# A first unit of 256 tokens among the bias rounds, then four units of 512 rows

## The edit

The last 64 rows of every sequence are taken together as unit 0, of 256 tokens. The attention of these rows (16 tiles of 128 rows, each with the 64 rows of two sequences) is placed between the bias rounds from the ninth on; the block of the bias that it needs is computed and stored first. Its scores, transposes and output run unsplit, on single operands. Units 1 to 4 are the first 512 rows of one sequence each: each head has four tiles of 128 rows, and the dense matmuls and the output matmuls of attention have 512 columns. Unit 0's dense matmuls have 256 columns. Tiles of fewer than 128 rows are gone. The rings of probability and bias tiles go from 6 and 4 to 4 and 3, the staging buffers of the second layer's weights from 3 to 2. During unit 0's dense work the transposed tiles go to two banks of PSUM by turns, and later to one. The second dense layer keeps its six steps of 384 tokens.

The core of the diff; the last lines are those of TensorE's order.

```diff
-T1 = S // 2
-UNITS = 2 * B
-QT, SHORT = 192, 96
+T1 = S
+UNITS = B
+HALF = S // 2
 JC = (S + P - 1) // P
 KEY0 = [min(c * P, S - P) for c in range(JC)]
 FULL = S // P
-HALF = S - FULL * P
-TOK = 384
-PARTS = B * S // TOK
+TOK = FULL * P
+REST = S - TOK
+NREST = B * REST
+PARTS = 1 + B
 T2 = 384
 V2 = B * S // T2
 OT = T2 // P
 W1C, W2C = (KC + KC) * P, (2 * KC + KC) * P
+QT = REST
 RT = S // QT
-GQ = 12
+GQ = 4
 ROWSTEP = QT // 4
 TABC = (RT - 1) * QT + ROWSTEP - 1
 TABN = S + TABC
-W2_STAGES = 3
-EV = 6
-PR, BR = 6, 4
+EARLY = S + ROWSTEP
+W2_STAGES = 2
+EV = 3
+PR, BR = 4, 3
 BIG = 3.0e38
 EPS = 1e-9
 
-Head = namedtuple("Head", "n unit h seq row0 col0 nt rows tile0")
...
+Head = namedtuple("Head", "n unit h seq")
+HEADS = [Head(i, 1 + i // H, i % H, i // H) for i in range(B * H)]
 NH = len(HEADS)
...
+NT = FULL
+
+PAIRS = 2
+RTILES = H * PAIRS
+TILES = RTILES + NH * NT
+NBIAS = H + NH * NT
+
+
+def width(u):
+    return NREST if u == 0 else TOK
+
+
+def tile_of(hd, t):
+    return RTILES + hd.n * NT + t
+
+
+def bias_of_tile(tile):
+    return tile // PAIRS if tile < RTILES else H + tile - RTILES
+
+
+def last_tile_with(bias):
+    return PAIRS * bias + PAIRS - 1 if bias < H else RTILES + bias - H
+
+
+
+STORES = [B] + [1] * B
+Y_SUM = [16 * sum(STORES[:u]) for u in range(PARTS + 1)]
+
+
+NQUAD = RT * GQ
+BLOCKS = [RT - 1] + list(range(RT - 1))
+BEFORE = 8
+STEP_ROUNDS = [2] * 14 + [0] * 2
...
+            load_rest_q()
+            load_rest_k(0)
+            load_rest_v(0)
+            load_rest_k(1)
+            store_bias(0)
+            load_rest_v(1)
+            rows_stored(1)
+            for i in range(BR):
+                load_bias(i)
+            load_k(0)
+            load_q(0)
+            store_bias(1)
+            done = 2
+            w1_early = iter(range(4))
+            for k in range(RTILES):
+                h = k // 2
+                while done < RT and GQ * (done + 1) <= step_first[k + 1]:
+                    store_bias(done)
+                    done += 1
+                if k % 2:
+                    if h + 2 < H:
+                        load_rest_k(h + 2)
+                    if h + BR < H:
+                        load_bias(h + BR)
+                    if h >= 1 and h + 1 < H:
+                        load_rest_v(h + 1)
+                if k >= 6 and k % 2 == 0:
+                    for c in islice(w1_early, 1):
+                        load_w1(c)
+            for i in range(H, H + BR):
+                rows_stored(1 + 2 * (i - H + 1))
+                load_bias(i)
+            load_k(1)
+            load_q(1)
+            rows_stored(RT)
...
+            def rest_step(k):
+                first = step_first[k]
+                for i in range(STEP_ROUNDS[k]):
+                    if first + i + 1 < NQUAD:
+                        features(first + i + 1)
+                    if i == 0:
+                        exp_tile(k)
+                    evacuate(first + i)
+                    if i == 0 and k >= 1:
+                        rest_copy(k - 1)
+                if k >= 3 and k % 2:
+                    rest_x((k - 3) // 2)
...
+            def rest_step(k):
+                first = step_first[k]
+                score(k)
+                for i in range(STEP_ROUNDS[k]):
+                    if first + i + 1 < NQUAD:
+                        features(first + i + 1)
+                    if i == 0:
+                        inverse(k)
+                if k >= 2 and k % 2 == 0:
+                    rest_ends((k - 2) // 2)
+                if k >= 3 and k % 2:
+                    rest_x((k - 3) // 2)
...
+            def rest_scores(k):
+                h, p = k // PAIRS, k % PAIRS
+                if k == 0:
+                    eng.wait_ge(p_rq, 1)
+                if p == 0:
+                    eng.wait_ge(d_rk[h % 2], 32 * (h // 2 + 1))
+                wait(eng, v_score, k)
+                for a in range(2):
+                    part = slice(64 * a, 64 * a + 64)
+                    for i in range(2):
+                        mm = eng.matmul(rest_bank[64 * i:64 * i + 64, a, 0:HALF], rest_q[part, 2 * i + p, h, :],
+                                        rest_k[h % 2][part, 2 * i + p, :], start=True, stop=True)
+                mm.then_inc(e_score, 1)
+
+            def rest_transposed(k):
+                eng.wait_ge(p_norm, k + 1)
+                wait(eng, ra_pt, k)
+                for c in range(FULL):
+                    mm = eng.transpose(ps_pt[:, c * P:(c + 1) * P], prob[:, k % PR, c * P:(c + 1) * P], ident[:, :])
+                mm.then_inc(e_pt, 1)
+
+            def rest_transposed_ends(h):
+                wait(eng, ra_x, h)
+                wait(eng, rv_x, h)
+                if h == 0:
+                    eng.wait_ge(v_psi, 1)
+                for p in range(PAIRS):
+                    mm = eng.transpose(ps_h[:, p * P:(p + 1) * P], prob[:, (PAIRS * h + p) % PR, S - P:S], ident[:, :])
+                mm.then_inc(re_end, 1)
+
+            def rest_output(h):
+                eng.wait_ge(ra_pt, PAIRS * (h + 1))
+                eng.wait_ge(rv_end, h + 1)
+                eng.wait_ge(d_rv[h % 2], 16 * (h // 2 + 1))
+                for p in range(PAIRS):
+                    for c in range(JC):
+                        pt = rest_pt[h % 2 * PAIRS + p][:, c, :] if c < FULL else rest_end[h % 2][:, p, :]
+                        for i in range(2):
+                            mm = eng.matmul(rest_out[64 * i:64 * i + 64, p * REST:(p + 1) * REST],
+                                            rest_v[h % 2][:, 2 * i + p, c, :], pt[:, 64 * i:64 * i + 64],
+                                            start=c == 0, stop=c == JC - 1)
+                mm.then_inc(re_o, 1)
...
+            def transposed(hd, t):
+                tile = tile_of(hd, t)
                 eng.wait_ge(p_norm, tile + 1)
+                if hd.unit == 1:
+
+                    wait(eng, v_pt, hd.n * NT + t - 1)
+                    if hd.n == 0:
+                        eng.wait_ge(ra_pt, RTILES)
+                        eng.wait_ge(v_score, RTILES)
+                    elif t == 1:
+                        eng.wait_ge(v_x, hd.n)
+                else:
+                    wait(eng, v_pt, hd.n * NT + t)
                     if t == 0:
                         eng.wait_ge(v_x, hd.n)
+                    elif t == 2:
+                        eng.wait_ge(v_end, 2 * hd.n + 1)
+                for c in range(FULL):
+                    mm = eng.transpose(pt_bank(hd, t)[:, c * P:(c + 1) * P], prob[:, tile % PR, c * P:(c + 1) * P], ident[:, :])
                 mm.then_inc(e_pt, 1)
 
+            def transposed_end(hd, half):
+                wait(eng, v_end, 2 * hd.n + half)
+                if hd.unit > 1:
+                    eng.wait_ge(v_pt, hd.n * NT + 2 * half + 2)
                 for i in range(2):
+                    mm = eng.transpose(end_bank(hd)[:, i * P:(i + 1) * P],
+                                       prob[:, tile_of(hd, 2 * half + i) % PR, S - P:S], ident[:, :])
+                mm.then_inc(e_end, 1)
+
+            def output(hd):
+                eng.wait_ge(v_pt, (hd.n + 1) * NT)
+                eng.wait_ge(v_end, 2 * (hd.n + 1))
+                eng.wait_ge(p_vlo, hd.n + 1)
+                for c in range(FULL):
+                    eng.matmul(ps_pt[:, :], vv[:, c, :, :].rearrange("p a d -> p (a d)"),
+                               pt_flat[0][:, c * TOK:(c + 1) * TOK], start=c == 0, stop=False)
+                eng.matmul(ps_pt[:, :], vv[:, FULL, :, :].rearrange("p a d -> p (a d)"), pt_last, start=False, stop=False)
+                for c in range(FULL):
+                    mm = eng.matmul(ps_pt[:, :], vv[:, c, :, :].rearrange("p a d -> p (a d)"),
+                                    pt_flat[1][:, c * TOK:(c + 1) * TOK], start=False, stop=c == FULL - 1)
                 mm.then_inc(e_o, 1)
...
+                    for i, (ww, x) in enumerate(((w_hi, x_hi), (w_hi, x_lo), (w_lo, x_hi))):
+                        mm = eng.matmul(hidden_bank(u, c)[:, w], ww[:, cols], x[:, d, w], start=d == 0 and i == 0,
...
+                    for i, (ww, g) in enumerate(((w_hi, g_hi), (w_hi, g_lo), (w_lo, g_hi))):
+                        mm = eng.matmul(y_bank(u, d), ww[:, cols], g[c % 2][:, w],
+                                        start=c == 0 and i == 0 and (u > 0 or d % 2 == 0),
...
+                if u == 0:
+                    gaps = [2, 3, 3, 3, 1] if c else [2, 2, 2, 2, 1]
+                    transposed(v, 0)
+                    layer_work(gaps[0])
+                    transposed(v, 1)
+                    transposed_end(v, 0)
+                    next_scores(0)
+                    layer_work(gaps[1])
+                    transposed(v, 2)
+                    next_scores(1)
+                    layer_work(gaps[2])
+                    transposed(v, 3)
+                    transposed_end(v, 1)
+                    next_scores(2)
+                    layer_work(gaps[3])
```

(210 more changed lines are left out.)

1383 lines of the change are left out of this document (501 added, 882 removed).

## The computation

```python
scores = scale * np.matmul(q, k.transpose(0, 1, 3, 2))          # 4 x 8 x 576 x 576
x = (np.log1p(np.abs(rel)) / psi_i)[..., None]                  # rel = i - j, psi_i = log1p(max(i, 1))
h = np.maximum(x @ w1 + b1, 0.0)                                # 576 x 576 x 32
bias = h @ w2                                                   # 576 x 576 x 8 heads
attn = softmax(scores + bias.transpose(2, 0, 1)[None], axis=-1)
x = np.matmul(attn, v)                                          # as 2304 x 512
h = x @ w_in; x = (h - np.tanh(h)) @ w_out                      # 512 -> 2048 -> 512
g = x @ w_gate; out = (g / (1 + exp(-g)) * (x @ w_val)) @ w_out2  # 512 -> 1536 -> 512
```

## Baseline

| | before |
|---|---|
| time, median of 3 runs | 1205.42 us (1204.7 to 1205.65) |
| span of the profiled execution | 1203.5 us |
| TensorE matmul busy | 1178.2 us (98%), 7354 matmuls |
| VectorE busy | 603.8 us (50%) |
| ScalarE busy | 565.3 us (47%) |
| GpSimd busy | 535.7 us (45%) |
| chain that ended last | TensorE 90%, VectorE 5%, ScalarE 2% |

### One profiled run, no edit

The page is one execution under the profiler, slowest core; times in us unless marked ns, Lnnn a source line. Parts: engine busy times, 40 slices in busy tenths (PEclk is TensorE's granted clock), DMA queues, the critical chain, the costliest instruction groups (busy, mean ns, idle before and its releaser), DMA issues.

```text
span 1203.5 us, 20247 instructions
## 1 busy us (share of the span) xinstructions
PE 1178.2 (98%) x7354; PEld 1082.2 (90%) x7354; DVE 603.8 (50%) x1371; ACT 565.3 (47%) x1164; POOL 535.7 (45%) x585
## 2 busy tenths in 40 slices
PE   7789999999999999999999999999999999999998
PEld 4366899999999999999999999999999999999998
DVE  8977888756666666666666444311212112121111
ACT  8987676655565555556555545312212122121211
POOL 2266777665666558777877422111111111111111
PEclk9999999999999999999999999999999999999999
DMA  7798664443444335444544433100000000000000
GB/s 229 219 266 252 217 190 142 139 120 110 122 132 127 103 86 172 139 135 125 169 135 134 142 132 119 39 27 27 27 1 27 27 27 27 1 27 1 27 1 27
DMA packets 77763, 125.46 MB, mean 104 GB/s; under 512 B 17120, under 2 KB 40672, under 8 KB 77664
## 3 DMA queue, kind: packets, MB, share of 16 engines
q1 hardware_dynamic: 77664, 124.16, 34.7%
HBM read 104.07 MB, written 20.05 MB: 103 GB/s over the span
## 4 chain that ended last, share of the span: by engine, by line
PE 90%; DVE 5%; ACT 2%; issue 1%; POOL 1%; DMA 0%; POOLq 0%; DVEq 0%; ACTq 0%
PE ps_y L1571 16%; PE ps_h L1552 15%; PE ps_s L1687 13%; PE ps_y L1698 12%; PE ps_h L1687 6%; PE ps_pt L1687 6%; PE ps_s L1466 6%; PE ps_pt L1523 6%; PE ps_pt L1485 5%; DVE feat L1148 1%; PE ps_pt L1552 1%; DVE feat_third L1148 1%; PE ps_y L1451 1%; PE ps_pt L1495 1%; PE ps_y L1507 1%
## 5 line engine op out<-in xcount | busy, mean ns | idle before, releaser
L791 POOL TENSOR_TENSOR fr<-tanh_b,fr 128x384 fp32r<-128x384 f32 x72 | 73.0, 1014 | 378.1 <-ACT fr L1081 378.1
L1571 PE MATMUL ps_y<-fr,wbuf 128*128 128x384 f32 x1152 | 230.0, 337 | 0.0
L1552 PE MATMUL ps_h<-fr,wbuf 128*128 128x384 f32 x1056 | 206.6, 339 | 0.8 <-DVE g_b L1217 0.4
L1571 PEld LDWEIGHTS ps_y<-fr,wbuf 128*128 128x128 f32 x1152 | 198.2, 188 | 0.8 <-POOL fr L726 0.7
L1552 PEld LDWEIGHTS ps_h<-fr,wbuf 128*128 128x128 f32 x1056 | 181.6, 188 | 2.2 <-DVE g_b L1217 0.9
L852 ACT ACTIVATE prob<-prob,negmax 128x576 f32<-128x576 f32 (+1 forms) x160 | 124.0, 775 | 122.4 <-DVE negmax L1184 121.9
L721 POOL TENSOR_SCALAR prob<-prob,rowinv 128x576 f32<-128x576 f32 (+1 forms) x160 | 134.2, 840 | 86.2 <-DVE rowinv L1195 86.0
L726 POOL TENSOR_TENSOR fr<-g_b,fr 128x384 fp32r<-128x384 f32 x96 | 100.3, 1045 | 138.6 <-ACT fr L883 138.6
L1698 PE MATMUL ps_y<-wbuf,fr 128*128 128x512 f32 x648 | 161.1, 393 | 0.0
L1698 PEld LDWEIGHTS ps_y<-wbuf,fr 128*128 128x128 f32 x648 | 120.5, 188 | 22.1
L1200 DVE TENSOR_TENSOR wbuf<-ps_pt,wbuf 128x512 fp32r<-128x512 f32 (+1 forms) x136 | 91.5, 673 | 51.2 <-ACT wbuf L866 46.8
(11 more groups left out here) (139 smaller groups left out, 1948.4 us busy)
## 6 DMA issues: line engine op xcount, KB each, us to landing
biasb<-bias_scratch SPq DMA_DIRECT2D x64, 288.0 KB, 3.1
raw<-k_t SPq DMA_DIRECT2D x59, 288.0 KB, 3.0
biasb<-bias_scratch SPq DMA_DIRECT2D x64, 216.0 KB, 2.8
bias_scratch<-w_raw SPq DMA_DIRECT2D x72, 144.0 KB, 2.9
biasb<-bias_scratch SPq DMA_DIRECT2D x64, 144.0 KB, 3.0
w_raw<-w_chunks SPq DMA_DIRECT2D x16, 512.0 KB, 5.3
prob<-w_chunks SPq DMA_DIRECT2D x8, 768.0 KB, 4.2
raw<-v_p SPq DMA_DIRECT2D x36, 160.0 KB, 2.3
```

The lines of the kernel that those rows point to most:

```text
L1552: mm = eng.matmul(hidden_bank(u, c)[:, 0:TOK], w[:, cols], x[:, d, :], start=d == 0 and i == 0, stop=d == KC - 1 and i == 2)
L1571: mm = eng.matmul(ps_y[:, d, 0:TOK], w[:, cols], g[c % 2], start=c == 0 and i == 0, stop=c == C1 - 1 and i == 2)
```

## Measured

Run time went up by 6.9%.

| | before | after |
|---|---|---|
| time, median | 1205.06 us | 1288.43 us (1287.04 to 1289.27) |
| ratio to before | | 1.069 (95% interval 1.0675 to 1.0706) |
| span of the profiled execution | 1203.5 us | 1286.6 us |
| TensorE matmul busy | 1178.2 us (98%), 7354 matmuls | 1168.3 us (91%), 6866 matmuls |
| first dense matmul of the first layer | 120.5 us | 120.0 us |

The kernel became 83 us slower, with 488 fewer matmuls. The part before the dense work and the second layer last as long as before; the whole loss lies between 120 us and the second layer, 628.6 us before and 712.2 us after.

What follows compares the result with a forecast made beforehand. The prediction took TensorE to bound the kernel from about 120 us on, with the length of the stage before added. It summed 1205 - 20 - 18 + 15 = 1182 us, range 1163 to 1200.

Steps and rivals of the forecast that it cites:

- TensorE's work: From about 120 us on: first layer's dense matmuls 7 us less, attention 13 us less, together 20 us shorter.
- What is given back: Stalls in the slots of unit 0 and in later slots, together about 15 us added.
- the single transpose bank: In the slots after unit 0, waiting for this bank loses some 0.3 us a slot.
- Unit 0's slots: In unit 0, VectorE and ScalarE, near 12.5 us each, hold up TensorE's 13 us by 1 to 2 us a slot.
- The front: Before dense work: 16 tiles share the bias rounds, some 25 us; dense work begins near 102 us, 18 us less.
- The strongest case against the forecast: First 230 us: VectorE and ScalarE queues lock step, dense work from 118 us, total 1218 us; chance of slower 0.08.

## Afterwards

### Why the prediction was wrong

The main cause of the 83 us: TensorE, which in the kernel before hardly ever waited in this part, waits in every slot that combines a head of attention with dense work. In the 24 slots with 512-column dense work it waits for the one bank of PSUM (the memory that TensorE writes) that takes all transposed tiles. With three banks for them in place of one, and all matmuls and copies kept in number and size, the kernel took 1239.3 us in place of 1288.4: 49 us of the loss. That kernel is no way out, as two of its dense sums share a bank and the result is wrong; it shows what the wait costs. In the eight slots of unit 0, GpSimd's split of the next k stood 5.1 us behind a wait for a weight copy; with it put ahead the kernel took 1274.3 us, 14 us less. With both edits it took 1224.9 us. The last 20 us over the kernel before are not taken apart by a run: TensorE then still stands idle for 23 us in unit 0's slots and for 13 us behind them, mostly in the three slots in which the dense work passes to the next unit, and the 13 us that the dense work and the heads saved count against that.

Point by point:

- **TensorE's work: about right.** The forecast priced a matmul of 512 columns at 0.225 us, one of 256 at 0.13, a head of 512 rows at 6.9 us. This gives slots of 13.2 us in unit 0 and 17.7 us in units 1 to 3, and 8 x 13.2 + 24 x 17.7 + 86 = 616 us up to the second layer, against 628.6 us before. With the waits for the bank away, an ordinary slot of units 1 to 3 measured 17.4 us, with TensorE busy throughout. The gain is 13 us and not the 20 of the forecast, because the second layer, which did not change, was priced at 448 us and lasts 454.4, and the 6 us missing there were put down to the heads of 192 rows, which the change takes away.
- **What is given back: the step that failed.** The forecast put it at 15 us, with 0.3 us per slot for the single transpose bank and 1 to 2 us for unit 0's slots. It was 712.2 - 616 = 96 us. A slot of units 1 to 3 lasted 20.0 us on the mean, 2.3 too many, 24 times: 56 us. A slot of unit 0 lasted 17.4 us, 4.2 too many, 8 times: 34 us. The other 6 us lie behind them, where unit 4's dense work alone lasted 92 us and not 86. Of the 56 us, about 37 lie in the 20 ordinary slots of 19.4 or 19.7 us, and about 20 in the three at the change of a unit, of 23.0 to 25.1 us, of which the forecast had nothing. The forecast saw that the bank is single and gave no working for its 0.3 us a slot. The bank is written, copied out by ScalarE and VectorE, and written again, and with both queues free such a turn took 2.1 us (345.48 to 347.61), which the transposes and two pieces of dense work just about cover. The queues are mostly not free. In the turn ahead of a slot's second end transposes ScalarE's copy stood behind an exponential of 0.78 us, and TensorE waited 0.6 to 0.9 us in each ordinary slot. In a slot's first turn VectorE's copy also stood behind the split of q (0.69 or 1.84 us) and two inverses, and the turn took 3.2 or 3.5 us under dense work of 2.3 us. At the change of a unit the split of the next unit's x, 2.91 us in the one at 419.41, stands in VectorE's queue ahead of the copy of the output out of the same bank, and TensorE's next transposes waited 2.81 us.
- **Why the kernel before did not wait.** It had the same single bank. But a head of 384 rows had three tiles and one set of end transposes, the dense pieces between two turns were four and three, with four score matmuls beside them behind every tile, and its turns came 3.2 and 2.8 us apart without a wait. The change made it four tiles and two sets of end transposes a slot, seven turns with the output in place of five, with two pieces in most of the gaps and no scores in those ahead of the end transposes. The longer matmul did not make up for it: two pieces of 512 columns are 1.35 us, three of 384 are 1.58. That it was the number of turns and the gaps, and not another part of the rearrangement, is read from the two timelines; no run went back to five turns.
- **Order and gaps are parts of one cause.** With VectorE's copy put ahead of the split of q, the kernel took 1276.8 us; with three pieces ahead of the end transposes in place of two, 1279.9 us. Each took away the wait it was aimed at (15.1 to 2.0 us, 19.4 to 2.7 us) and left the other. That the chain of score and exponential sets the ordinary slot is ruled out by the run with more banks, which kept that chain and fell to 17.4 us a slot.
- **Unit 0's slots.** That VectorE and ScalarE would hold them up was said; that GpSimd would do so, by the order of its queue and not its load, was not. With the split of k put ahead a slot took 15.4 us. The rest, 2.2 us a slot over the matmuls' price, goes with waits of the scores for VectorE (13.4 us over ten waits) and of transposes for the normalisation (8.8 us). Which of load and order makes them was not separated.
- **The front: nothing gained where 18 us were forecast.** The dense work starts at 120.0 us and not at 102. The forecast added up busy times of VectorE and ScalarE and left out the way of the bias to the scratch tensor and back. In the trace after, VectorE's first score waits 6.20 us for the bias block that was stored a moment before and is read back, and the bias rounds stand behind it in its queue, so TensorE is idle for 6.75 us; at the hand-over to the first head of 512 rows the same wait is 4.61 us. The other 7 us were not traced, and no run took these waits away, so that they are what holds the front is argued from the trace and not shown.
- **The strongest case against the forecast** had been put as dense work from 118 us, unit 0's slots of 17 us and 1218 us in all. The first two came true (120.0 and 17.4). It too had only small stalls in the later slots, which hold the largest part of the loss; and a slower kernel was given a chance of 0.08.

In the trace after, both waits of the front are in VectorE's timeline:

```profile
27.39 0.76 DVE L1004 CUSTOM_DVE_ANT_0 prob<-ps_y,biasb 128x576 f32<-128x576 f32 x1 [6.20 <-DMA biasb<-bias_scratch]
...
111.43 0.76 DVE L1004 CUSTOM_DVE_ANT_0 prob<-ps_s,biasb 128x576 f32<-128x576 f32 x1 [4.61 <-DMA biasb<-bias_scratch]
```

In units 1 to 4 there was no second bank to be had. The Trainium skill, page "PSUM — Partial Sum Buffer", section "Specifications (TRN2)", gives eight banks of 2 KiB per partition, 512 FP32 values each. The kernel agrees: ps_y holds four, ps_s two, ps_h and ps_pt one each. Unit 0's sums of 256 columns go two to a bank and leave two of ps_y's free for transposed tiles. A sum of 512 columns fills its bank, so nothing was free while units 1 to 4 accumulate, and the run with more banks had to put two sums into one.

### What to carry to other kernels

Where an engine's order is a fixed interleave, a change of tile size has to be costed turn by turn: for every buffer that is written, copied out and written again, compare the work laid between two writes with the whole turn, including what stands ahead of each copy in its in-order queue. Sums of busy time per engine do not show this: here TensorE, the busiest engine, was at 88% between 400 and 600 us, and the kernel was 83 us slower with fewer matmuls. A single buffer that never made anyone wait in the profile before may have had no more slack than one piece of work, so read its turns from the timeline before making them more frequent.

### What the runs showed of the hardware that was not expected

- VectorE's split of q, 64 x 512, took 1.84 us at 342.44 us in the kernel after and 0.69 us at 343.99 us with only VectorE's order changed. In the first case GpSimd was subtracting two operands at that time:

```profile
342.41 1.31 POOL L605 TENSOR_TENSOR fr<-g_all,fr 128x512 fp32r<-128x512 f32 x1
```

  342.41 + 1.31 is 343.72, and VectorE's instruction ended 0.56 us later, at 344.28. The Trainium skill, page "SBUF — State Buffer", section "SBUF: two separate sides", says that VectorE with two SBUF inputs and a GpSimd instruction that reads SBUF share a pair of ports as an exclusive lock that is held for a whole instruction. The row agrees with it: the longer time is that of waiting for GpSimd's subtraction to end, 1.28 us, and most of its own 0.69 after that. The long split stands in about every second ordinary slot. In the others the split starts just ahead of GpSimd's subtraction and takes 0.69 us, and it is the inverse behind it that is long, 0.90 us in place of 0.17, and ends with that subtraction (362.08 + 1.75 = 363.83):

```profile
361.99 0.69 DVE L990 SCALAR_TENSOR_TENSOR fr<-raw,fr 64x512 fp32r<-64x512 f32 x1
...
362.08 1.75 POOL L605 TENSOR_TENSOR fr<-g_all,fr 128x512 fp32r<-128x512 f32 x1
...
362.97 0.90 DVE L1012 TENSOR_SCALAR small<-small 128x2 f32<-128x2 f32 x1 [0.29 <-ACT prob L691]
```

  Either way VectorE's copy comes late: TensorE waits 0.84 us in the one kind of slot and 0.54 in the other. Without the extra 1.15 or 0.73 us VectorE would have been free before ScalarE's copy ended (343.79 and 363.49), and its own would have begun some 0.9 and 0.6 us earlier (estimates from these rows), which is all of either wait. So the first turn's share of the loss may go back to GpSimd's subtraction beside VectorE as much as to the order of the queue; no run took that subtraction away by itself.
- The granted clock of TensorE fell to half (1.2 of 2.4 GHz) for some stretches in the kernel after; in the kernel before every stretch had 1.00. At the front TensorE stood idle for 6.75 us up to 29.99 us, and from 26 to 34 us the clock was 0.50; the same comes between 100 and 120 us (0.74 on the mean), at the hand-over:

```profile
20.00:40.00 20.00, 12.94 (x134) 5.35 (x130) 11.65 (x29) 12.16 (x21) 1.99 (x2) 0.74 0.67 191
```

  In units 1 to 3 the ordinary slots had 1.00. Of the two slots of 25 us at the change of a unit one had 1.00 and the other 0.93, so the clock did not set their length either.
